# Probabilities turned on VectorE, two steps at once, and the activations' low half made on GpSimd

## What was changed

From step 20 on TensorE no longer turns the probabilities. In every odd round of the program (odd g) VectorE's `turn_two(g - 1)` turns those of steps g - 1 and g straight from `probs` into `probsT` in SBUF: for each of the 4 x 4 blocks of 32 queries by 32 keys one `transpose` instruction, whose free dimension runs over up to eight slots (two steps, two heads, two key tiles), so that one block holds values of two steps. Blocks that the mask leaves empty are left out of the slots. ScalarE's copy from PSUM goes, and `values` of the two steps runs in the next even round, right after `hidden1`. In the first 29 rounds ScalarE writes the ReLU twice, once in full (`h_full`) and once rounded, and GpSimd makes the low half from these two instead of VectorE; `hidden1` then waits for ScalarE's high half alone. The kinds of "extra" change their order to k, x, q, they stand between `hidden1` and `outward1`, and VectorE and ScalarE take them in the same round; the centring of a tile comes after the next step's bias. A first tile's probabilities now lie in the second half of `probs`.

```diff
--- before.py
+++ after.py
@@ -51,6 +51,7 @@
     EXTRA = 16
     AHEAD = 8
     ROOM = STEPS - ALONE + 1
+    POOLED = STEPS - ALONE
     WIDE = AHEAD + 2 * ROOM
     slopes = [2.0 ** (-8.0 * (h + 1) / H) for h in range(H)]
     FAR = MASKED / slopes[-1]
@@ -110,6 +111,7 @@
         xT_lo = sb("xT_lo", [P, 2, KC, CH], F32R)
         hT_hi = sb("hT_hi", [P, 2, CH], F32R)
         hT_lo = sb("hT_lo", [P, 2, CH], F32R)
+        h_full = sb("h_full", [P, CH])
         xc = sb("xc", [P, 2, C])
 
 
@@ -177,7 +179,7 @@
             n, j = g // PAIRS, g % PAIRS
             if g >= ALONE:
 
-                kind, n = (("q", n + 1), ("x", n - 1), ("k", n + 1), ("", 0))[j]
+                kind, n = (("k", n + 1), ("x", n - 1), ("q", n + 1), ("", 0))[j]
             elif 1 <= g < PAIRS:
                 kind, n = {1: ("q", 1), 3: ("q", 2)}.get(g, ("", 0))
             elif g == ALONE - 1:
@@ -267,6 +269,8 @@
 
             s.u_ready = sem(f"u_ready{n}")
             layers.append(s)
+        h_full_ready = sem("h_full_ready")
+        h_lo_pooled = sem("h_lo_pooled")
         mix_hi = sem("mix_hi")
         mix_lo = sem("mix_lo")
         mix_read = sem("mix_read")
@@ -277,6 +281,14 @@
         last_done = sem("last_done")
         stored = sem("stored")
 
+        def pool_has(r):
+
+            return r < POOLED
+
+        def low_half(r):
+
+            return (h_lo_pooled, r + 1) if pool_has(r) else (layers[0].h_lo_ready, r + 1 - POOLED)
+
         def splits_in(r):
 
             return 2 if r < ROOM else 3
@@ -503,6 +515,12 @@
                     pool.wait_ge(hi_split, u - AHEAD + 1)
                 nc.gpsimd.tensor_tensor(w_lo(u), stage[:, u % 3, :], w_hi(u).bitcast(F32), ALU.subtract
                                         ).then_inc(split, 1)
+
+            def relu_lo(r):
+
+                pool.wait_ge(layers[0].h_hi_ready, r + 1)
+                nc.gpsimd.tensor_tensor(hT_lo[:, r % 2, :], h_full[:], hT_hi[:, r % 2, :].bitcast(F32), ALU.subtract
+                                        ).then_inc(h_lo_pooled, 1)
 
             def window(n):
 
@@ -554,6 +572,8 @@
                     if g % 2 == 0 and g < 2 * AHEAD:
                         split_lo(next(units))
                 else:
+                    if pool_has(g - ALONE):
+                        relu_lo(g - ALONE)
                     for _ in range(splits_in(g - ALONE)):
                         split_lo(next(units))
 
@@ -625,15 +645,13 @@
             def turn_probs(g):
 
                 pe.wait_ge(probs_ready, g + 1)
-                if g > ALONE:
-                    wait_extra(g - 1)
-                elif g >= 2:
+                if g >= 2:
 
                     pe.wait_ge(probsT_ready, g - 1)
                 m = 1 if (g // PAIRS) % T == 0 else 2
                 for a in range(2):
-                    for j in range(m):
-                        mm = pe.transpose(ps[:, t_bank(g), (a * m + j) * P:(a * m + j + 1) * P],
+                    for j in range(2 - m, 2):
+                        mm = pe.transpose(ps[:, t_bank(g), (2 * a + j) * P:(2 * a + j + 1) * P],
                                           probs[:, g % 2, a, j * P:(j + 1) * P], ident[:])
                 mm.then_inc(probs_turned, 1)
 
@@ -653,10 +671,10 @@
                 m = 1 if i == 0 else 2
                 for a in range(2):
                     h = 2 * pair + a
-                    for j in range(m):
-                        tile = n - (m - 1) + j
-                        mm = pe.matmul(ps[:, o_bank(n), h * D:(h + 1) * D], probsT[:, g % 2, a * m + j, :],
-                                       vt[:, tile % 3, h * D:(h + 1) * D], start=j == 0, stop=j == m - 1)
+                    for j in range(2 - m, 2):
+                        tile = n - 1 + j
+                        mm = pe.matmul(ps[:, o_bank(n), h * D:(h + 1) * D], probsT[:, g % 2, 2 * a + j, :],
+                                       vt[:, tile % 3, h * D:(h + 1) * D], start=j == 2 - m, stop=j == 1)
                 mm.then_inc(pv_done, 1)
 
             one, two = layers
@@ -720,7 +738,7 @@
                     wait_extra(alone_extras[-2])
                 if r >= 1:
 
-                    pe.wait_ge(one.h_lo_ready, r)
+                    pe.wait_ge(*((one.h_hi_ready, r) if pool_has(r - 1) else low_half(r - 1)))
                 for a in range(KC):
                     cols = slice(a * P, (a + 1) * P)
                     mm = three(pe, ps[:, H_BANK, :], w_hi(u)[:, cols], w_lo(u)[:, cols],
@@ -733,7 +751,7 @@
                 u = c * 2 * NF1 + w2_pos(f, NF1)
                 if tiles[0] == 0:
                     pe.wait_ge(split, u + 1)
-                    pe.wait_ge(one.h_lo_ready, r + 1)
+                    pe.wait_ge(*low_half(r))
                 for t in tiles:
                     if f == 0 and c > 0:
 
@@ -746,34 +764,27 @@
                     elif t == CT - 1:
                         mm.then_inc(one.o_done, 1)
 
-            for r in range(ROUNDS + 1):
+            turn_probs(ALONE)
+            scores(ALONE + 1)
+            hidden1(0)
+            values(ALONE)
+            last_extra = -1
+            for r in range(1, ROUNDS + 1):
                 g = ALONE + r
-                if r == 0:
-
-                    turn_probs(g)
-                    scores(g + 1)
-                    hidden1(r)
-                    values(g)
-                    continue
-                if r == 1:
-
-                    turn_probs(g)
                 if r < ROUNDS:
                     hidden1(r)
-                if r > 1 and g < STEPS:
-                    turn_probs(g)
-                if r >= 1:
-                    outward1(r - 1, range(CT // 2))
+                if g % 2 == 0 and ALONE + 1 < g <= STEPS:
+                    values(g - 2)
+                    values(g - 1)
+                if extra_of(g)[0] and g < STEPS + PAIRS:
+                    if last_extra > 0:
+                        wait_extra(last_extra)
+                    extra(g)
+                    last_extra = g
+                outward1(r - 1, range(CT // 2))
                 if g + 1 < STEPS:
                     scores(g + 1)
-                if r >= 1:
-                    outward1(r - 1, range(CT // 2, CT))
-                if g < STEPS:
-                    values(g)
-                if g < STEPS + PAIRS:
-                    if g >= STEPS:
-                        wait_extra(g - 1)
-                    extra(g)
+                outward1(r - 1, range(CT // 2, CT))
 
             def turn_xc(L, n0, j):
 
@@ -916,7 +927,7 @@
                 n = g // PAIRS
                 w = P if n % T == 0 else W
                 for a in range(2):
-                    y = probs[:, g % 2, a, 0:w]
+                    y = probs[:, g % 2, a, W - w:W]
                     h = 2 * (g % PAIRS) + a
                     e = nc.scalar.activation(y, y, ACT.Exp, bias=neg_max[:, g % 4, a:a + 1], scale=-1.0,
                                              accum_out=sums[:, n % 2, h:h + 1])
@@ -927,9 +938,9 @@
                 if g >= 2:
 
                     act.wait_ge(pv_done, g - 1)
-                m = 2 if (g // PAIRS) % T == 0 else 4
-                nc.scalar.copy(probsT[:, g % 2, 0:m, :],
-                               ps[:, t_bank(g), 0:m * P].rearrange("p (n q) -> p n q", n=m)
+                kept = slice(1, 4, 2) if (g // PAIRS) % T == 0 else slice(0, 4)
+                nc.scalar.copy(probsT[:, g % 2, kept, :],
+                               ps[:, t_bank(g), :].rearrange("p (n q) -> p n q", n=4)[:, kept, :]
                                ).then_inc(probsT_ready, 1)
 
             def patch_v(n):
@@ -954,6 +965,11 @@
                         act.wait_ge(acc_done, CT * (c + 1))
                     else:
                         act.wait_ge(one.o_done, c * (NF1 - 1) + f + 1)
+                if pool_has(r):
+                    if r:
+
+                        act.wait_ge(*low_half(r - 1))
+                    nc.scalar.activation(h_full[:], ps[:, H_BANK, :], ACT.Relu).then_inc(h_full_ready, 1)
                 nc.scalar.activation(hT_hi[:, r % 2, :], ps[:, H_BANK, :], ACT.Relu).then_inc(one.h_hi_ready, 1)
 
             def dense_tile(m, t, i):
@@ -992,16 +1008,16 @@
                     extra(max(g - 1, 2))
             for r in range(ROUNDS):
                 g = ALONE + r
-                extra(g - 1)
-                if g % PAIRS == 0 and g < STEPS:
-                    patch_v(g // PAIRS - 1)
                 if r == 0:
 
+                    extra(g - 1)
                     copy_turned(g)
                     exponents(g + 1)
                 relu_hi(r)
-                if 0 < r < STEPS - ALONE:
-                    copy_turned(g)
+                if r:
+                    extra(g)
+                if g % PAIRS == 0 and g < STEPS:
+                    patch_v(g // PAIRS - 1)
                 for _ in range(splits_in(r)):
                     split_hi(next(units))
                 if 0 < r < STEPS - ALONE - 1:
@@ -1144,9 +1160,12 @@
```

(48 more changed lines are left out.)

## The program it belongs to

```python
def _attn_ref(q, k, v, n_global, n_local):      # q, k, v: 2 x 8 heads x 768 x 64
    scores = scale * np.matmul(q, k.transpose(0, 1, 3, 2))
    is_global = pos[None, :] < int(n_global)     # n_global = 8
    is_local = (rel >= 0) & (rel < int(n_local)) # n_local = 96
    keep = is_global | is_local
    scores = scores + bias[None, :, :, :]        # -slope of the head * distance
    scores = np.where(keep, scores, -1000000000.0)
    scores = scores - np.max(scores, axis=-1, keepdims=True)
    a = np.exp(scores)
    a = a / (np.sum(a, axis=-1, keepdims=True) + 1e-09)
    return np.matmul(a, v).astype(np.float32)

def _moe_ref(x, g_ln, w_ch1, w_ch2):             # 512 -> 2048 -> 512 channels
    xn = (x - mu) / np.sqrt(var + 1e-06) * g_ln
    ch = np.maximum(xn @ w_ch1, 0.0) @ w_ch2
    return (x + ch).astype(np.float32)

def _moe2_ref(x, w_tok1, w_tok2, w_ch1, w_ch2):  # 768 -> 256 -> 768 tokens, 512 -> 1536 -> 512 channels
    xt = x.transpose(0, 2, 1)
    h = np.maximum(xt @ w_tok1, 0.0) @ w_tok2
    u = x + h.transpose(0, 2, 1)
    h2 = np.maximum(u @ w_ch1, 0.0) @ w_ch2
    return (u + h2).astype(np.float32)
```

## The kernel as it stood

| | |
|---|---|
| time, median of 3 runs | 637.5 us (636.86 to 637.52) |
| profiled execution, its own time | 638.45 us |
| its span in the profile | 636.7 us |
| TensorE matmul busy | 619.4 us, 97% |
| VectorE busy | 224.2 us, 35% |
| ScalarE busy | 236.8 us, 37% |
| GpSimd busy | 195.2 us, 31% |
| TensorE's share of the chain that ended last | 90% |

### One profiled run, no edit

How to read it: one execution, slowest core, us unless ns; L and a number is a source line. 1 busy time by engine, 2 the same in 40 slices (tenths; PEclk the granted TensorE clock), 3 DMA queues, 4 the chain that set the end, 5 groups by cost and what they waited for, 6 DMA issues and landing times.

```text
span 636.7 us, 8561 instructions
## 1 busy us (share of the span) xinstructions
PE 619.4 (97%) x3168; PEld 523.3 (82%) x3168; DVE 224.2 (35%) x515; ACT 236.8 (37%) x524; POOL 195.2 (31%) x212
## 2 busy tenths in 40 slices
PE   4999999999999999999999999999999999999997
PEld 3988788888888888888888888788888888888886
DVE  3489635243435443423331111863122212221112
ACT  3577564544444644443454445511111111111110
POOL 7445234343434343333667777400000000000000
PEclk9999999999999999999999999999999999999999
DMA  5544333342323242222545455100000100010001
GB/s 133 127 119 95 106 87 99 84 116 82 100 83 100 82 107 61 77 71 68 142 142 146 143 139 147 51 0 1 1 0 1 66 0 0 0 66 1 1 0 66
DMA packets 81590, 46.38 MB, mean 73 GB/s; under 512 B 39953, under 2 KB 72209, under 8 KB 81553
## 3 DMA queue, kind: packets, MB, share of 16 engines
q1 hardware_dynamic: 81264, 45.89, 26.1%
q10 hardware_dynamic: 288, 0.00, 0.0%
HBM read 42.73 MB, written 3.15 MB: 72 GB/s over the span
## 4 chain that ended last, share of the span: by engine, by line
PE 90%; DVE 4%; issue 2%; DMA 1%; ACT 1%; POOL 1%; ACTq 0%; DVEq 0%
PE ps L566 27%; PE ps L568 27%; PE ps L567 27%; PE ps L658 4%; PE ps L636 3%; DVE probs L1157 1%; PE ps L576 1%; PE ps L785 1%; PE ps L582 1%; PE ps L588 1%; DMA limits<-in_n_local 1%; POOL w_lo_a L504 1%; DVE qT_lo L1167 1%; DMA stage<-in_moe_w_ch 0%; ACT probs L921 0%
## 5 line engine op out<-in xcount | busy, mean ns | idle before, releaser
L504 POOL TENSOR_TENSOR w_lo_a<-stage,w_hi_a 128x512 fp32r<-128x512 f32 x94 | 121.8, 1317 | 168.5 <-ACT w_hi_a L887 167.8
L566 PE MATMUL ps<-xT_hi,w_hi_a 128*128 128x512 f32 (+1 forms) x240 | 96.6, 403 | 0.9 <-DVE xT_lo L1221 0.5
L566 PE MATMUL ps<-w_hi_a,hT_hi 128*128 128x512 f32 x232 | 94.0, 405 | 0.0
L568 PE MATMUL ps<-xT_hi,w_lo_a 128*128 128x512 f32 (+1 forms) x240 | 93.9, 391 | 0.0
L567 PE MATMUL ps<-xT_lo,w_hi_a 128*128 128x512 f32 (+1 forms) x240 | 93.4, 389 | 0.0
L568 PE MATMUL ps<-w_hi_a,hT_lo 128*128 128x512 f32 x232 | 90.8, 391 | 0.0
L567 PE MATMUL ps<-w_lo_a,hT_hi 128*128 128x512 f32 x232 | 90.7, 391 | 0.0
L1025 ACT ACTIVATE hT_hi<-ps 128x512 fp32r<-128x512 f32 x36 | 21.5, 598 | 170.2 <-PE ps L568 170.2
L1328 DVE SCALAR_TENSOR_TENSOR hT_lo<-ps,hT_hi 128x512 fp32r<-128x512 f32 x36 | 24.9, 691 | 149.4 <-ACT hT_hi L1025 149.4
L1236 DVE SCALAR_TENSOR_TENSOR hT_lo<-ps,hT_hi 128x512 fp32r<-128x512 f32 x48 | 33.2, 691 | 120.8 <-ACT hT_hi L957 120.8
L957 ACT ACTIVATE hT_hi<-ps 128x512 fp32r<-128x512 f32 x48 | 28.7, 598 | 113.0 <-PE ps L568 113.0
(11 more groups left out here) (105 smaller groups left out, 987.0 us busy)
## 6 DMA issues: line engine op xcount, KB each, us to landing
stage<-in_moe_w_ch SPq DMA_DIRECT2D x120, 256.0 KB, 2.9
q_raw<-in_q SPq DMA_DIRECT2D x12, 256.0 KB, 3.1
k_raw<-in_k SPq DMA_DIRECT2D x12, 256.0 KB, 3.1
vt<-in_v SPq DMA_DIRECT2D x12, 256.0 KB, 3.3
out<-x SPq DMA_DIRECT2D x12, 256.0 KB, 2.1
stage<-in_moe_w_tok SPq DMA_DIRECT2D x6, 256.0 KB, 2.8
gain<-in_moe_g_ln SPq DMA_DIRECT2D x1, 256.0 KB, 5.0
limits<-in_n_global ACTq DMA_DIRECT2D x1, 1.0 KB, 3.3
```

The lines of the kernel that those rows point to most:

```text
L504: nc.gpsimd.tensor_tensor(w_lo(u), stage[:, u % 3, :], w_hi(u).bitcast(F32), ALU.subtract).then_inc(split, 1)
L566: pe.matmul(dst, a_hi, b_hi, start=first, stop=False)
L568: return pe.matmul(dst, a_lo, b_hi, start=False, stop=last)
```

## Timing with the edit

New time over old: 0.9821, so faster.

The changed kernel takes 626.28 us (median of 4 runs, 625.28 to 626.6) against 637.51 us: ratio 0.9821, 95% interval 0.9806 to 0.9837, 11.2 us less. The point forecast was 624 us.

The account below looks back on a forecast made before the run. TensorE was taken to bound the kernel; 24 steps at 0.52 us and 4 at half that save 13.5 us, ScalarE unchanged, 0 to 3 us allowed for centred tiles: 624 us from 637.51, range 618 to 632.

Parts of the forecast that it names:

- The price of a step: Transposes leaving TensorE: 0.52 us saved in each of 24 steps, half that in 4, 13.5 us together, bounds 11.5 and 18.
- The term that was mis-sized: Waits for values and low halves covered by use a round later; 0 to 3 us allowed for all centred tiles.
- VectorE's load: Turning passes on VectorE: 0.35 us for 256 elements, 0.2 for 128, 3.8 us a pair; VectorE has room.
- rounds of 8.2 us: VectorE's room: two rounds of 8.2 us, its 6.0 us of work in them becoming some 8.4 of 15.5 us.
- The rival: VectorE's 32-partition passes cost 0.8 us at any length, 17.4 us a pair, 2 us delay each: about 651 us; slower 0.11.
- GpSimd's half: Low half made on GpSimd: about 1.3 us more a round there, for which it has room.

## Afterwards

### Why the prediction was right

The kernel went from 637.51 to 626.28 us. The main cause is TensorE's own time: it is busy without a break where the attention is interleaved with the first MLP (80.00 of 80 us after the change, 89.87 of 90 before), and 104 transposes left it. With as many dead transposes put back into the changed kernel, waiting for no probabilities and read by nobody, it took 638.26 us, as long as the kernel before (637.46 us measured beside it). In the trace they cost 11.46 us over the 28 steps.

**The price of a step.** The forecast took 0.44 us for four transposes as a lower bound, from the distances between matmuls, and 0.52 us on average with waits that it put down to ScalarE's exponentials: 13.5 us. Put back as dead work, four transposes measured 0.44 us, and all of them 11.46 us. More went than the transposes: the stretch from ScalarE's high half in round 0 to that in round 30, which holds the 28 steps and round 29, went from 227.18 to 215.60 us, 11.58 us less, although a new wait of 2.03 us came into it. So about 2.1 us (11.58 + 2.03 - 11.46) went beside the transposes, and together that is 13.6 us. The term was sized right; the cause of its smaller part was misread.

TensorE did turn late, by 0.25 us, in six of the 28 steps of the kernel before, 1.5 us together. But the exponentials of such a step were done some 3.5 us earlier. What ends 0.14 us before the turning starts, in all six, is VectorE's low half of a q tile: that tile was turned into the same PSUM bank in the step before, and the program waits until VectorE has read it. In the changed kernel no probabilities go through that bank. The other 0.6 us of the 2.1 are not assigned to a cause, so that the forecast's average came so close is in part luck. Here is one of the six in the kernel before, the end of the exponentials, VectorE's low half, and the turning:

```profile
205.28 0.19 ACT L921 ACTIVATION_READ_ACCUMULATOR probs<-probs,neg_max 128x1 f32 x1
207.48 1.39 DVE L1167 SCALAR_TENSOR_TENSOR qT_lo<-ps,qT_hi 64x512 fp32r<-64x512 f32 x2 [3.13 <-ACT qT_hi L897]
209.01 0.63 PE L636 MATMUL ps<-ident,probs 128*128 128x128 f32 x4
```

**The term that was mis-sized.** The forecast took the waits for low halves as covered, since they are used a round later, and allowed 0 to 3 us only for the centred tile, which VectorE delivers late, at the turning of that tile. There it cost nothing: in every round of the stretch TensorE turned the tile 0.23 us after the start of the matmul before it, as without a wait. In one such round VectorE was done with it at 199.04 us and TensorE came to it at 199.26; the place was tight, but it held. The time was lost once, in round 29, the first whose low half goes back to VectorE: the low half stands there behind the finishing and centring of the last tile, the next `hidden1` must wait until VectorE has read the PSUM bank of the hidden block, and TensorE stood still for about 2 us. With that round too left to GpSimd the stretch was 2.03 us shorter in the trace. The times of the two (626.28 and 624.8 us) have overlapping intervals, so the trace alone shows it. This wait is most of the difference between the forecast 13.5 us and the measured 11.2.

**VectorE's load.** The passes were put at 0.2 us for 128 elements and 0.35 for 256, 3.8 us a pair; they took 0.303 and 0.432 us, 5.57 us a pair. The estimate had scaled a pass of 512 elements down in proportion and so had left out the part that each pass pays: the two shapes differ by 0.129 us for 128 elements, which leaves, as an estimate from these two, about 0.17 us that does not depend on the length. The Trainium skill, "VectorE: DVE Perf Modes", section on the TRN2 errata, gives a measured fixed term of about 150 cycles at 0.96 GHz; by it the estimates would be 0.29 and 0.42 us, and the trace agrees. The low estimate did no harm, since VectorE was busy for 51.63 of 80 us and the values of a pair are used only in the round after the turning. The forecast's rounds of 8.2 us were too long as well: in the kernel before, 30 rounds took 227.18 us, 7.6 us each, so VectorE had less room than it reckoned with, and still enough.

**The rival.** The strongest way to a slower kernel was that VectorE, at 0.8 us a pass, would hold up each pair. The passes, at 0.303 and 0.432 us, were far from that. But the order of VectorE's work is where a danger lay: with the turning kept and the low half put back on VectorE, behind its other work of the round, the kernel took 682.88 us, 45 us more than before the change, with VectorE busy for only 44.61 and 48.32 of 80 us.

**GpSimd's half.** The forecast gave the move of the low half no gain of its own, only room. Made alone in the kernel before, it measured 637.39 us against 637.46: nothing. Its worth is that 56.6 us are lost (682.88 against 626.28) when the turning is there and the low half is not moved, as the two changes stand in this program: TensorE waited 41.5 us for low halves there. Whether another order of VectorE's work would do without GpSimd was not tried.

### What to carry over

Where one engine is busy all the time, work taken off it is worth the distance between the starts of its neighbours (here 0.44 us for four transposes), even if the engine that takes it over needs 5.57 us for what took 0.88 on the first. What decides is where the new work stands in the other engine's order: whatever the bottleneck waits for within the round must not stand behind it, and the last round, where a helper's share ends, is to be looked at by itself. To price a removed piece, put it back as dead work. And what a late start waited for is to be looked for in the work that ended just before it, here VectorE's reading of a shared bank, and not in the input that comes to mind first.

### What the runs showed of the hardware

TensorE's granted clock fell in the kernel with the turning on VectorE and the low half put back there: a mean of 0.94 from 120 to 200 us and 0.96 from 200 to 280, and 0.68 from 150 to 160, against 1.00 in the changed kernel. Matmuls of 512 columns there follow each other every 0.43 us instead of 0.23, the lower of the clock's two levels (1.2 GHz against 2.4). There are four such stretches between round 0 and round 30, and each begins at the end of a stand of TensorE of about 3.5 us, from one start to the next, or at most 1.3 us behind it: from 151.08 us TensorE stood for a low half until 154.56, and the matmuls after it start 0.43 us apart. Eleven of them cost about 2.2 us more in that round (11 x 0.20). Not every such stand is followed by it: from 80.15 us TensorE stood just as long, until 83.64, and went on at 0.23 us. Why the one and not the other is not shown.

```profile
150.00:160.00 10.00, 6.91 (x20) 5.05 (x19) 9.48 (x26) 1.10 (x4) 1.32 (x2) 0.68 0.36 99
```

GpSimd's low half (128x512) took 1.28 us at the least and 1.31 at the most, and 1.29 to 1.31 where VectorE's passes ran beside it all the time. VectorE's passes of 128 elements took 0.30 to 0.31 us beside work of GpSimd and 0.29 to 0.31 without: the two did not hold each other up. The Trainium skill, "SBUF — State Buffer", section on who interferes with whom, says that a VectorE instruction with at most one SBUF input, outside the two-port modes, doesn't contend with GpSimd. The trace agrees, if the passes, which have one input, run outside those modes; in which mode they run no run here shows.
